# The first chunks' x transfers and sorted rows: which queue issues them, and in which order

## What was changed

Chunk 0's six x transfers, and the last three of chunk 2's, are issued by ScalarE, right behind its cast of that chunk's y and a wait for VectorE's low part. SyncE issues the sorted rows of chunk 2 as soon as chunk 0's y is summed, and no x transfer at chunk 0. All other chunks stay as they were.

```diff
--- before.py
+++ after.py
@@ -370,6 +370,23 @@
         def mlp_n(u, sl):
 
             return FT1 * u + sl if u >= 0 else None
+
+        X_ON_ACT = {0: (0, 6), 2: (3, 6)}
+
+        def store_x(eng, g, first, end):
+
+            u, j = divmod(g, CPU)
+            eng.wait_ge(s["y_low"], g + 1)
+            y = yHL[:, :].bitcast(F32).rearrange("p (b n) -> p b n", n=P)
+            x = xv(u).bitcast(F32)[:, :, j * P:(j + 1) * P]
+            moves = ((x[0:D, 0:6, :], y[0:D, 0:6, :]),
+                     (x[D:D2, 0:6, :], y[YM:YM + D, 0:6, :]),
+                     (x[D2:P, 0:2, :], y[0:P - D2, 6:8, :]),
+                     (x[D2:P, 2:4, :], y[YM:YM + P - D2, 6:8, :]),
+                     (x[D2:D2 + 16, 4:6, :], y[P - D2:D, 6:8, :]),
+                     (x[D2 + 16:P, 4:6, :], y[YM + P - D2:YM + D, 6:8, :]))
+            for dst, src in moves[first:end]:
+                eng.dma_start(dst, src).then_inc(s[f"x_dma{u % 2}"], 16)
 
         def store_x2(sp, u):
             sp.wait_ge(s["mlp1_out_act"], 2 * (u + 1))
@@ -698,23 +715,6 @@
                 sp.dma_start(w3o_dram[i * P:(i + 1) * P, :], w3_row[:, (i % W3_SLOTS) * DM:(i % W3_SLOTS + 1) * DM]
                              ).then_inc(s[f"w3_row_stored{i % W3_SLOTS}"], 16)
 
-            def store_x(g):
-
-                u, j = divmod(g, CPU)
-                if g == CPU:
-                    for i in range(W3_SLOTS):
-                        sp.wait_ge(s[f"w3_row_stored{i}"], 16 * len(range(i, FT2, W3_SLOTS)))
-                sp.wait_ge(s["y_low"], g + 1)
-                y = yHL[:, :].bitcast(F32).rearrange("p (b n) -> p b n", n=P)
-                x = xv(u).bitcast(F32)[:, :, j * P:(j + 1) * P]
-                done = s[f"x_dma{u % 2}"]
-                sp.dma_start(x[0:D, 0:6, :], y[0:D, 0:6, :]).then_inc(done, 16)
-                sp.dma_start(x[D:D2, 0:6, :], y[YM:YM + D, 0:6, :]).then_inc(done, 16)
-                sp.dma_start(x[D2:P, 0:2, :], y[0:P - D2, 6:8, :]).then_inc(done, 16)
-                sp.dma_start(x[D2:P, 2:4, :], y[YM:YM + P - D2, 6:8, :]).then_inc(done, 16)
-                sp.dma_start(x[D2:D2 + 16, 4:6, :], y[P - D2:D, 6:8, :]).then_inc(done, 16)
-                sp.dma_start(x[D2 + 16:P, 4:6, :], y[YM + P - D2:YM + D, 6:8, :]).then_inc(done, 16)
-
             load_a(0)
             sp.dma_start(cst[:, 0:2 * P + 3], consts).then_inc(s["constants_dma"], 16)
             for j in range(FT2):
@@ -733,8 +733,13 @@
                         for i in range(len(w3_banks), FT2):
                             store_w3(i)
                     if (g := chunk(u, sl, "YU")) is not None:
-                        store_x(g)
-                        if g % CPU == 0:
+                        if g == 0:
+                            scatter_last(0)
+                        if g == CPU:
+                            for i in range(W3_SLOTS):
+                                sp.wait_ge(s[f"w3_row_stored{i}"], 16 * len(range(i, FT2, W3_SLOTS)))
+                        store_x(sp, g, 0, X_ON_ACT.get(g, (6, 6))[0])
+                        if g > 0 and g % CPU == 0:
                             scatter_last(g // CPU)
                         if g + 2 < NC:
                             load_v(g + 2)
@@ -1072,6 +1077,7 @@
                             act.wait_ge(s["y_low"], g)
                             act.wait_ge(s[f"x_dma{(g - 1) // CPU % 2}"], x_landed(g - 1))
                         act.copy(yv(0), bP[:, :].rearrange("p (i n) -> p i n", n=P)).then_inc(s["y_high"], 1)
+                        store_x(act, g, *X_ON_ACT.get(g, (6, 6)))
                     if n is None:
                         for p, t in steps(u, sl):
                             pre(p, t)
```

## The computation

```python
for t in range(S):                       # the kernel does this in chunks of 128 tokens
    S_re, S_im = ar*S_re - ai*S_im + kv, ar*S_im + ai*S_re
    y[:, :, t] = einsum('bhd,bhde->bhe', q[:, :, t], S_re)
x = y.transpose(0, 2, 1, 3).reshape(B*S, H*D)
h = x @ w_in                             # 384 -> 2048
x = (h * clip(h + 3, 0, 6) / 6) @ w_out  # 2048 -> 384
out = ((x @ w1) * (x @ w2)) @ w3 @ w_out2
```

## Where the time went without the edit

| | |
|---|---|
| time, median of 3 runs | 940.62 us (940.35 to 945.43) |
| profiled execution: its own time | 941.65 us |
| span of its profile | 939.9 us |
| TensorE matmuls, busy | 879.1 us (94%) |
| VectorE, busy | 497.0 us (53%) |
| ScalarE, busy | 430.7 us (46%) |
| mean granted TensorE clock, 60 to 80 us | 0.87 |
| mean granted TensorE clock, 80 to 100 us | 0.79 |
| TensorE busy, 60 to 80 us | 10.21 us of 20 |

### One profiled run, no edit

One profiled execution on the slowest core, in us unless ns is written; L12 is line 12 of the kernel. 1 busy time (PEld: TensorE's weight loads), 2 busy tenths in 40 slices (PEclk: granted clock), 3 DMA queues, 4 the chain that ended last, 5 costly groups with the idle time before them and its releaser, 6 DMA issues.

```text
span 939.9 us, 14826 instructions
## 1 busy us (share of the span) xinstructions
PE 879.1 (94%) x5721; PEld 806.7 (86%) x5721; DVE 497.0 (53%) x797; ACT 430.7 (46%) x653; POOL 71.6 (8%) x64
## 2 busy tenths in 40 slices
PE   6976977799999999998999999999999999999996
PEld 3655877698998989998989999998888888888885
DVE  5797578688688687697687443742121111111111
ACT  5755565666656646745755323742122222222211
POOL 1000000000000000000000000002221131312121
PEclk9997999999999999999999999999999999999998
DMA  9678331633433333334342325201020202010001
GB/s 350 200 232 268 53 94 43 169 94 94 119 95 104 109 94 110 103 109 119 84 114 61 95 59 186 92 18 42 1 68 1 68 1 68 1 37 31 4 30 36
DMA packets 65753, 85.86 MB, mean 91 GB/s; under 512 B 8208, under 2 KB 51856, under 8 KB 65680
## 3 DMA queue, kind: packets, MB, share of 16 engines
q1 hardware_dynamic: 65680, 84.87, 30.2%
HBM read 45.22 MB, written 11.01 MB: 60 GB/s over the span
## 4 chain that ended last, share of the span: by engine, by line
PE 56%; DVE 14%; ACT 13%; issue 10%; SPq 4%; DMA 2%; DVEq 0%; ACTq 0%
PE hb L950 11%; PE hb L809 8%; PE acc L829 8%; PE acc L972 8%; PE bQ L950 5%; PE bR L950 5%; PE acc L903 3%; DVE g_sb L1265 3%; PE bP L972 3%; DVE gL L1218 2%; DVE x_sb L1155 2%; ACT t_sb L1054 2%; SPq L344 1%; ACT gH L1044 1%; PE hb L903 1%
## 5 line engine op out<-in xcount | busy, mean ns | idle before, releaser
L809 PE MATMUL hb<-xHL,winH 128*128 128x384 f32 x768 | 163.2, 347 | 9.7 <-DMA xHL<-yHL 9.6
L829 PE MATMUL acc<-gH,woutH 128*128 128x384 f32 x384 | 129.8, 338 | 17.7 <-DVE gL L1218 10.7
L1044 ACT CAST gH<-g_sb 128x384 fp32r<-128x384 f32 x128 | 65.8, 514 | 172.6 <-DVE g_sb L1265 172.6
L809 PEld LDWEIGHTS hb<-xHL,winH 128*128 128x128 f32 x768 | 134.2, 192 | 12.4 <-DMA xHL<-yHL 10.4
L1356 POOL TENSOR_TENSOR pL<-p_sb,pH 128x512 fp32r<-128x512 f32 x48 | 67.0, 1395 | 856.4 <-ACT pH L1105 856.4
L829 PE MATMUL acc<-gH,woutL 128*128 128x384 f32 x384 | 128.9, 336 | 0.0
L829 PE MATMUL acc<-gL,woutH 128*128 128x384 f32 x384 | 128.6, 335 | 0.0
L1265 DVE SCALAR_TENSOR_TENSOR g_sb<-t_sb,hb 128x384 f32<-128x384 f32 x128 | 70.9, 554 | 94.4 <-ACT t_sb L1054 88.2
L1054 ACT ACTIVATE t_sb<-hb,cst 128x384 f32<-128x384 f32 x128 | 74.1, 579 | 59.7 <-PE hb L809 59.5
L829 PEld LDWEIGHTS acc<-gH,woutH 128*128 128x128 f32 x384 | 72.3, 188 | 22.2 <-issue 19.1
L809 PE MATMUL hb<-xHL,winL 128*128 128x384 f32 x384 | 88.3, 338 | 0.0
(11 more groups left out here) (152 smaller groups left out, 1588.9 us busy)
## 6 DMA issues: line engine op xcount, KB each, us to landing
F<-QKc SPq DMA_DIRECT2D x48, 146.2 KB, 3.1
F<-QKs SPq DMA_DIRECT2D x48, 146.2 KB, 3.1
xHL<-yHL SPq DMA_DIRECT2D x48, 144.0 KB, 2.7
QKs<-in_qk_x_dram SPq DMA_DIRECT2D x8, 768.0 KB, 5.5
AR<-in_a_re_x_dram SPq DMA_DIRECT2D x8, 576.0 KB, 3.9
AI<-in_a_im_x_dram SPq DMA_DIRECT2D x8, 576.0 KB, 5.4
v_sb<-in_v_dram SPq DMA_DIRECT2D x24, 192.0 KB, 2.6
x_dram<-x_sb SPq DMA_DIRECT2D x24, 192.0 KB, 2.1
```

What stands on the lines that cost most here:

```text
L809: mm = pe.matmul(o, w[:, kk * DF1 + ft * P:kk * DF1 + (ft + 1) * P], xv(u)[:, 2 * kk + part, :], start=(i == 0), stop=(i == 8))
L829: mm = pe.matmul(acc[m][:, 0:UNIT], w[:, ft * DM + m * P:ft * DM + (m + 1) * P], gg[:, (n % 3) * UNIT:(n % 3 + 1) * UNIT], start=(ft == 0 ...
L1044: act.copy(gH[:, (n % 3) * UNIT:(n % 3 + 1) * UNIT], g_sb[:, :]).then_inc(s["hswish_high"], 1)
```

## Timing with the edit

The edit hardly moved the run time (+0.36%).

The changed kernel takes 946.23 us (median of 14 runs, 944.84 to 948.09), the kernel before 942.67 us in the same sessions (14 runs, 940.35 to 946.74). The ratio is 1.0036, with a 95% interval of 1.0023 to 1.0049: slower by about 3.4 us, and within 0.5%.

A forecast was written before the change was run, and what follows sets the result against it. It took a prologue chain over several engines, ending last on ScalarE, as the bound: -1.4 + 2.6 = +1.2 us, set to +0.4 for up to 1.7 us of clock gain. It predicted 941.0 us, between 938.0 and 943.5.

The forecast's parts named there:

- this mechanism: Chunk 2, behind ScalarE's cast: waiting for VectorE's low part and issuing three transfers, 0.6 us each, adds about 2.6 us.
- an earlier start of unit 0 would only buy a wait: Unit 0's first matmul could start about 2 us sooner still, but ScalarE's path to the first g_sb ends last.
- the credit set against it: Before Z's decay for chunk 2: rows landing at least 4.1 us earlier end VectorE's 1.42 us wait; y about 1.4 us earlier.
- The step beside it: Chunk 0: ScalarE's six issues of x, some 4 us, fall into its idle time there.
- The way to slower that was named: An issue on ScalarE takes twice SyncE's 0.6 us; chunk 0's six also delay chunk 1; time 946 us.
- -1.4 + 2.6 = +1.2 us: ScalarE's path to the first g_sb: earlier chunk 2 y, less 1.4 us, plus wait and issues, 2.6 us.
- a full clock there could return up to 1.7 us: Products of chunk 2's y: if shorter idle time keeps TensorE at full clock, up to 1.7 us come back.

## Afterwards

### Why the prediction was wrong

**The main cause.** At chunk 2 ScalarE is the engine that the path goes through, and the change puts 3.1 us into that path: ScalarE executes in order, so behind its cast it first waits 0.75 us for VectorE's low part (cast ended 77.67, issue from 78.42) and then spends 2.24 us issuing three transfers, before the chain of activations and casts that ends in woutH and holds the first g_sb, VectorE's first gated product of unit 0. The stretch from that cast to the first g_sb grew from 11.15 to 14.28 us, and by as much in all three kernels with these issues. With only this part of the change the kernel took 945.21 us beside 942.33 (ratio 1.0025, 1.0012 to 1.0039); with everything but this part and its waits, 943.47 beside 941.75 (1.0011, 0.9996 to 1.0027); with all of it 1.0036. Two kernels that differ in this part alone, timed together, took 945.61 and 943.47 us.

**What was forecast right.** The prediction named this mechanism and sized it at 2.6 us (measured 3.04: the wait was as forecast, but three issues cost 0.75 us each and not 0.6). It also said that an earlier start of unit 0 would only buy a wait. With chunk 2's part alone that start came 0.16 us sooner, and not about 2, and TensorE still stood 3.31 us for g_sb after its second group.

**The step that failed** was the credit set against it: that the sorted rows, issued at least 4.1 us earlier, would land as much earlier, end VectorE's wait of 1.42 us before its decay of Z, and so bring chunk 2's y 1.4 us earlier. Chunk 2's y was cast 2.1 us later (77.08 against 74.98). Two things were wrong in it.

- The rows did not land earlier. They were issued 4.6 us sooner, but each took 7.2 to 8.2 us to land in place of 2.1 to 3.9, and the last one landed after 66 us where it had landed at 65.4. In the kernel before, the mean busy share of the DMA engines, as the profile counts it, was 1.06 from 52 to 58 us and 0.57 from 58 to 66: the rows were moved out of the emptier stretch into the full one. That fits the slower landing; no run tests it by itself. With the order alone, x issued behind the rows, the last row landed at 64.5 us, 0.9 sooner and not 4.1.
- Sending the rows first made chunk 0's x late, and the cast of chunk 1's y has to wait until x has left the buffer: it came between 65.45 and 66.19 us in all six kernels with the rows first, whether SyncE, ScalarE or GpSimd issued x, and at 61.72 and 62.20 us in the two with x first. The prediction looked at what the rows release and not at what the x transfers release. VectorE's wait for the rows ended only because VectorE itself came later (67.97 us against 65.48).

At the end this credit of 1.4 us became a cost of about 1 us by the ratios (1.6 to 1.7 by the medians): beside the 943.47 us above, the new order alone, with all x issued by SyncE, took 943.91 us beside 942.33 (1.0011, 1.0000 to 1.0023). That this is more than nothing is at the edge of what the intervals show.

**The step beside it**: that six issues at chunk 0, some 4 us, fall into idle time of ScalarE. They took 5.66 us, and ScalarE copied chunk 1's Kc at 59.08 us instead of 54.89; TensorE waited 1.34 us for it. Part of this hides behind the landing of x, which holds the cast anyway. With GpSimd issuing instead (in a kernel that also leaves out ScalarE's empty waits), Kc was on time, and the time was 943.11 us against 944.05 with ScalarE, a difference that the intervals do not settle.

**The way to slower that was named** gave 946 us, which is what was measured, but that is in part luck. It had an issue on ScalarE at twice 0.6 us and a delay of chunk 1. An issue took 0.94 us at chunk 0 and 0.75 at chunk 2; chunk 1 was delayed, but by the landing of x, whichever engine issued it, and most of the loss arose at chunk 2.

**The sum.** In place of -1.4 + 2.6 = +1.2 us on the path the traces show +2.1 at the cast and +3.1 behind it, 5.2 us at the first g_sb. The medians differ by 3.6 us (ratio: 3.4). Part of the +2.1 belongs to the single execution: the kernel that lacks only chunk 2's part does the same up to that cast, and in its trace the cast came at 75.91 us, 0.9 late, with the products of chunk 2's y at a granted clock of 1.00; in the changed kernel's trace the granted clock was 0.63 from 74 to 77 us. The forecast had taken its +1.2 down to +0.4 because a full clock there could return up to 1.7 us. A granted 1.00 came in three of the six traces with the rows first (with GpSimd issuing, 1.5 of the 1.7 us came back) and not in the changed kernel's own; how often it comes was not settled. Single executions of the kernel before lay up to 6.4 us apart, and the pair of traces holds a low one and a high one.

**A part of the change that the prediction overlooked**: ScalarE now waits for VectorE's low part at every chunk, also where it issues nothing: 34.9 us in 18 waits between 100 and 640 us. With all of these taken away the ratio was 1.0034 beside 1.0036, so they cost nothing that these runs can tell. The same empty wait at chunk 2, on the path, cost 0.85 us of the stretch to the first g_sb.

### What to carry to other kernels

Moving transfers to a second engine's queue moves the issue time into that engine's program order: add up wait and issues, and look at what stands behind them there, at that very place. An engine that is busy for 46% of the span can be the one everything waits for during ten microseconds. When two groups of transfers swap places, list the waiters of both, and compare when each group lands and not when it is issued: here what came second released its waiter about 4 us later, and what came first landed no earlier.

### What the runs showed of the hardware

Issuing six transfers cost different times in different places. Chunk 0's x took SyncE 3.97 us in the kernel before (52.21 to 56.18) and 5.60 us when it issued them behind the rows; issued while SyncE issued the rows, they took ScalarE 5.66 to 6.30 us in four kernels, but GpSimd only 3.42 us. What makes an issue longer is not settled: the mean busy share of the DMA engines while these six were issued was much the same, 0.97 in the kernel before, 1.03 behind the rows, 1.03 in the changed kernel and 0.97 with GpSimd. Landing took longer beside the rows: medians of 7.9 us from GpSimd and 8.1 to 9.6 us from ScalarE, against 5.3 us before; issued by SyncE behind the rows, 4.3 us. From the view of the tile xHL from 50 to 66 us (chunk 0's transfers alone), the line on landing, kernel before, then after:

```profile
DMA to landing us min/median/max: 4.6/5.3/5.9
```

```profile
DMA to landing us min/median/max: 7.5/8.1/8.3
```

The Trainium skill, in "DMA: Bandwidth & Descriptors", section "Issuing engines are not separate DMA queues", says that transfers started by the scalar, sync or gpsimd engine run on the same 16 DMA engines and interleave, and that issuing from several engines saves only the issuing sequencer's time, "usually small relative to the DMA itself". The runs fit the first part: the mean busy share of the 16 engines from 58 to 66 us was, as the profile counts it, 0.57 before, 1.13 after and 1.07 with GpSimd, and the cast of chunk 1's y, which waits for x, started within the same 0.8 us (65.45 to 66.19 us) whichever of the three engines issued x. On the second they differ in size: at chunk 2 three issues took 2.24 us on ScalarE where one transfer took 2.5 us to land (median), and it was the wait and the issuing that cost the time.
